# Layer 2's expert outputs are turned to rows by a DMA transpose of 16-bit halves, and leave one tile later

**Trace summary.** The page is one execution under the profiler, slowest core; times in us unless marked ns, Lnnn a source line. Parts: engine busy times, 40 slices in busy tenths (PEclk is TensorE's granted clock), DMA queues, the critical chain, the costliest instruction groups (busy, mean ns, idle before and its releaser), DMA issues. The chain is left out here.

```text
span 1842.5 us, 53814 instructions
## 1 busy us (share of the span) xinstructions
PE 1816.2 (99%) x15316; PEld 1796.1 (97%) x15316; DVE 1359.7 (74%) x3525; ACT 1197.5 (65%) x2533; POOL 857.1 (47%) x1019
## 2 busy tenths in 40 slices
PE   8999999999999999999999999999999999999998
PEld 7999999999999999999999999999999999999998
DVE  6778888888888777787777787877655555555555
ACT  4767777777777766666656666655666666666664
POOL 6467764467775444444434444444333333333333
PEclk9999999999999999999999999999999999999999
DMA  8245442145452422122162212272211115241111
GB/s 328 104 157 188 163 158 76 59 150 189 167 176 100 135 73 64 51 54 57 54 183 52 57 54 55 54 191 52 65 46 46 46 46 180 76 146 46 46 46 35
DMA packets 246842, 185.47 MB, mean 101 GB/s; under 512 B 177429, under 2 KB 204180, under 8 KB 243168
## 3 DMA queue, kind: packets, MB, share of 16 engines
q1 hardware_dynamic: 221440, 133.74, 25.5%
q0 software_dynamic: 25312, 50.64, 7.7%
HBM read 71.79 MB, written 87.59 MB: 87 GB/s over the span
## 5 line engine op out<-in xcount | busy, mean ns | idle before, releaser
L1746 DVE SCALAR_TENSOR_TENSOR h_lo<-psum,h_hi 128x512 fp32r<-128x512 f32 x800 | 549.4, 689 | 321.1 <-ACT h_hi L1534 315.6
L1534 ACT ACTIVATE h_hi<-psum 128x512 fp32r<-128x512 f32 x800 | 477.0, 596 | 428.0 <-PE psum L1321 425.8
L1027 POOL DMA_INDIRECT out<-rows x200 | 196.7, 984 | 366.5 <-DVE rows L1767 328.7
L433 POOL DMA_INDIRECT y_bucket<-kv_store,place x200 | 197.3, 986 | 351.9 <-DVE place L386 295.1
L1321 PE MATMUL psum<-x_hi,w_split 128*128 128x256 f32 x1600 | 332.9, 284 | 5.1 <-DMA w_split<-w_table 3.3
L1321 PE MATMUL psum<-x_hi,w 128*128 128x256 f32 x1600 | 332.1, 283 | 4.3 <-DMA w<-w_table 3.5
L1338 PE MATMUL psum<-h_hi,w 128*128 128x256 f32 x1600 | 304.9, 276 | 0.6 <-DVE h_lo L1746 0.6
L433 POOL DMA_INDIRECT x_bucket<-rows,place x192 | 190.9, 994 | 232.3 <-DVE place L386 152.4
L1321 PEld LDWEIGHTS psum<-x_hi,w_split 128*128 128x128 f32 x1600 | 265.2, 188 | 6.0 <-issue 4.9
L1321 PEld LDWEIGHTS psum<-x_hi,w 128*128 128x128 f32 x1600 | 263.8, 188 | 5.0 <-issue 3.3
L1338 PEld LDWEIGHTS psum<-h_hi,w 128*128 128x128 f32 x1600 | 255.8, 188 | 0.7 <-DVE h_lo L1746 0.7
(11 more groups left out here) (178 smaller groups left out, 4377.9 us busy)
## 6 DMA issues: line engine op xcount, KB each, us to landing
w_table<-w_split SPq DMA_DIRECT2D x64, 512.0 KB, 3.8
w_raw<-in_moe_w SPq DMA_DIRECT2D x64, 256.0 KB, 4.6
kv_store<-in_kv SPq DMA_DIRECT2D x24, 512.0 KB, 10.8
q_in<-in_q SPq DMA_DIRECT2D x48, 256.0 KB, 2.7
w<-w_table SPq DMA_DIRECT2D x12, 1024.0 KB, 7.1
w_split<-w_table SPq DMA_DIRECT2D x8, 1024.0 KB, 6.6
kv_hi<-w_table SPq DMA_DIRECT2D x5, 1024.0 KB
y_bucket<-kv_store,place POOLq DMA_INDIRECT x200, 2.3
```

Source lines behind the costliest of these rows:

```text
L433: nc.gpsimd.indirect_dma_start(r.bucket[:, :], bass.IndirectOffsetOnAxis(r.place[:, g, s:s + 1], 0), r.rows[:, g, s, :], None, bounds_chec ...
L1027: nc.gpsimd.indirect_dma_start(out[:, :], bass.IndirectOffsetOnAxis(rows[:, g, s, ID:ID + 1], 0), rows[:, g, s, 0:D].bitcast(F32), None, b ...
L1534: nc.scalar.activation(h_hi[:, p, :], bank[p][:, :], ACT.Relu).then_inc(h_hi_done, 1)
L1746: nc.vector.scalar_tensor_tensor(h_lo[:, p, :], bank[p][:, :], 0.0, h_hi[:, p, :].bitcast(F32), ALU.max, ALU.subtract).then_inc(h_lo_done, 1)
```

**Old kernel.**

| what | value |
|---|---|
| time, median of 3 | 1843.78 us (1843.34 to 1844.65) |
| the profiled execution | 1844.29 us, its span 1842.5 us |
| mean granted TensorE clock | 0.998 of full speed |
| busy in 20 us of layer 2, mean of eight such stretches | TensorE 20.00 us, VectorE 11.77, ScalarE 12.71, GpSimd 6.89 |
| step from one matmul of 256 columns to the next in layer 2 | 0.11 to 0.12 us |
| one tile in layer 2 | 5.73 us |
| ScalarE's join of x, 512 halves (L1521) / eviction L1542 | 0.78 us / 0.385 us |
| issue of x's DMA transpose on SyncE's queue (L773) | 1.22 us |
| the last tile's rows are in `rows` (end of L1767) | 1835.9 us |

**Reference program.**

```python
def _moe2_ref(x, w_gate, w_output_gate, w1, w2):     # layer 2; E = 8, D = 128, F = 1024
    probs = softmax(x @ w_gate); e_idx = argmax(x @ w_gate)
    gate_w = probs[arange(N), e_idx]
    eom = 1.0 / (1.0 + exp(-(x @ w_output_gate)))
    for e in range(E):
        mask = e_idx == e
        h = maximum(x[mask] @ w1[e], 0.0)
        ye = h @ w2[e]
        out[mask] = gate_w[mask, None] * eom[mask, e, None] * ye
```

**Modification.** In layer 2 ScalarE now takes the result out of bank 4 as 16-bit halves, all low ones and then all high ones, into `y_halves`. A DMA transpose within SBUF, issued by SyncE, writes them turned into `y_turned`. VectorE joins the halves to float32 in `y_whole` and multiplies by the gate in a second instruction. This stands at tile c - 2 in VectorE's order where the rows of tile c - 1 stood. TensorE's turn is left to layer 1. The load of the tags is parted from the load of x and comes two tiles later, and the load of x waits for `x_joined` in place of `row_step`.

```diff
@@ -231,6 +231,9 @@
         x_halves = sb("x_halves", [P, 4, 2, BLOCK], U16)
         tags = sb("tags", [P, 4, SUB, PITCH - D], I32)
         x_whole = w_raw[:, 0, 0:2 * BLOCK].rearrange("p (k t) -> p k t", k=2)
+        y_halves = w_raw[:, 0, 2 * BLOCK:4 * BLOCK].bitcast(U16).rearrange("p (k t) -> p k t", k=2)
+        y_turned = w_raw[:, 1, 0:2 * BLOCK].bitcast(U16).rearrange("p (k r d) -> p k r d", k=2, d=D)
+        y_whole = w_raw[:, 1, 2 * BLOCK:3 * BLOCK].rearrange("p (s d) -> p s d", d=D)
         psum = ctx.enter_context(nc.psum_tensor("psum", [P, 8, 512], F32))
         bank = [psum[:, n, :] for n in range(8)]
...
@@ -653,6 +656,9 @@
         x_in = [sem(f"x_in{k}") for k in range(4)]
         tags_in = [sem(f"tags_in{k}") for k in range(4)]
         x_joined = sem("x_joined")
+        y_in = [sem(f"y_in{k}") for k in range(2)]
+        y_joined = sem("y_joined")
+        load_go = sem("load_go")
         x_hi_done = sem("x_hi_done")
         x_lo_done = sem("x_lo_done")
         up_done = sem("up_done")
...
@@ -765,21 +771,44 @@
                     with sp.Fori(first + LAG + E, first + HALF - n) as i:
                         iteration(i, n, None, False)
-                def load_x(i, c, layer, k):
+                def row_of(i, c, layer):
                     index = i * UNROLL + c - layer.first
                     at = layer.row0[0:1, index:index + 1] if isinstance(i, int) else layer.row0[0:1, bass.ds(index, 1)]
-                    row = sp.value_load(at, min_val=0, max_val=E * STRIDE)
-                    sp.dma_start_transpose(x_halves[:, c % 4],
-                                           layer.r.bucket[bass.ds(row, BLOCK), 0:D].bitcast(U16)).then_inc(x_in[k], 16)
-                    sp.dma_start(tags[:, c % 4], layer.r.bucket[bass.ds(row, BLOCK), D:PITCH]
+                    return bass.ds(sp.value_load(at, min_val=0, max_val=E * STRIDE), BLOCK)
+
+                def load_x(i, c, layer, k):
+
+                    sp.dma_start_transpose(x_halves[:, k], layer.r.bucket[row_of(i, c, layer), 0:D].bitcast(U16)) \
+                        .then_inc(x_in[k], 16)
+
+                def load_tags(i, c, layer, k):
+
+                    sp.dma_start(tags[:, k], layer.r.bucket[row_of(i, c, layer), D:PITCH]
                                  .rearrange("(s p) c -> p s c", p=P)).then_inc(tags_in[k], 16)
                 def next_x(i, c, n):
+
+                    if live(i, c, limit[0], UNROLL):
+                        wait(sp, x_joined, i, UNROLL, c - 3)
+                        sp.sem_inc(load_go, 1)
+                        load_x(i, c, layer_of(i, c, n), c % 4)
+
+                def next_tags(i, c, n):
                     if live(i, c, limit[0], UNROLL):
                         wait(sp, row_step, i, RS * UNROLL, RS * (c - 3))
-                        load_x(i, c, layer_of(i, c, n), c % 4)
+                        sp.sem_inc(load_go, 1)
+                        load_tags(i, c, layer_of(i, c, n), c % 4)
+
+                def turn_y(i, c, n):
+
+                    if layer_of(i, c, n).n == 2 and live(i, c, limit[0], UNROLL):
+                        wait(sp, yT_done, i, UNROLL, c + 1)
+                        sp.sem_inc(load_go, 1)
+                        wait(sp, y_joined, i, UNROLL, c - 1 - TILES)
+                        sp.sem_inc(load_go, 1)
+                        sp.dma_start_transpose(y_turned[:, c % 2], y_halves[:, c % 2]).then_inc(y_in[c % 2], 16)
                 def first_w(layer, c, m):
...
@@ -829,9 +858,11 @@
                     for c in range(UNROLL):
                         if at(i, c, EARLY - 3) or at(i, c, TILES + EARLY - 3):
                             ready(plan1 if n == 1 else plan2)
+                        turn_y(i, c - 1, n)
                         sel = opens(i, c + 2, n)
                         next_w(i, c + 2, n, sel, 0)
                         next_x(i, c + 3, n)
+                        next_tags(i, c + 1, n)
                         next_w(i, c + 2, n, sel, 1)
                         if at(i, c, TILES - 3 * UNROLL):
                             early(plan2, layers[2])
...
@@ -869,14 +901,19 @@
                         next_w(TIT - 2, c + 2, 1, sel, 0)
                         next_x(TIT - 2, c + 3, 1)
                         if c:
-                            wait(sp, row_step, TIT - 2, RS * UNROLL, RS * c)
+                            wait(sp, x_joined, TIT - 2, UNROLL, c)
                             load_x(TIT, c - 1, layers[2], c - 1)
+                        next_tags(TIT - 2, c + 1, 1)
+                        if c == UNROLL - 1:
+                            wait(sp, row_step, TIT - 2, RS * UNROLL, RS)
+                            load_tags(TIT, 0, layers[2], 0)
                         next_w(TIT - 2, c + 2, 1, sel, 1)
                     limit[0] = 2 * TILES
                     for k in range(UNROLL):
-                        for loaded in (x_in, tags_in):
-                            sp.wait_ge(loaded[k], 16 * (TIT - 1 + (k < 3)))
-                            sp.sem_inc(loaded[k], 16)
+                        sp.wait_ge(x_in[k], 16 * (TIT - 1 + (k < 3)))
+                        sp.sem_inc(x_in[k], 16)
+                        sp.wait_ge(tags_in[k], 16 * (TIT - 1 + (k < 1)))
+                        sp.sem_inc(tags_in[k], 16)
                 for i in range(TIT, TIT + 3):
                     body(i, 2)
                 last = layers[2].last(sp, plan2)
...
@@ -1342,17 +1381,14 @@
                 def tile_rows(i, c, n):
-                    if tile_live(i, c):
+                    if layer_of(i, c, n).n == 1 and tile_live(i, c):
                         if at(i, c, 0):
                             pe.wait_ge(oT_done, NBLK)
                         wait(pe, yT_done, i, UNROLL, c + 1)
                         wait(pe, row_step, i, RS * UNROLL, RS * c)
                         for s in range(SUB):
                             part = oT[:, c % 2, s * P:(s + 1) * P]
-                            if layer_of(i, c, n).n == 1:
-                                ins = nc.tensor.matmul(rows_ps(2)[:, s, :], part, gates[1][:, :], start=True, stop=True)
-                            else:
-                                ins = nc.tensor.transpose(rows_ps(2)[:, s, 2 * E:], part, ident[:, :])
+                            ins = nc.tensor.matmul(rows_ps(2)[:, s, :], part, gates[1][:, :], start=True, stop=True)
                         ins.then_inc(row_done, 1)
                 def placed_by(pe, r, group):
...
@@ -1533,13 +1569,20 @@
                         wait(act, down_done, i, HP * UNROLL, HP * (c - 1) + p + 1)
                         nc.scalar.activation(h_hi[:, p, :], bank[p][:, :], ACT.Relu).then_inc(h_hi_done, 1)
-                def yT_out(i, c):
-                    if tile_live(i, c):
-                        if at(i, c, 0) or at(i, c, 1):
-                            act.wait_ge(r1.row_done, NBLK - 1 + c)
-                        wait(act, down_done, i, HP * UNROLL, HP * (c + 1))
+                def yT_out(i, c, n):
+                    if not tile_live(i, c):
+                        return
+                    if at(i, c, 0) or at(i, c, 1):
+                        act.wait_ge(r1.row_done, NBLK - 1 + c)
+                    wait(act, down_done, i, HP * UNROLL, HP * (c + 1))
+                    if layer_of(i, c, n).n == 1:
                         wait(act, row_done, i, UNROLL, c - 1)
                         nc.scalar.activation(oT[:, c % 2, :], bank[4][:, 0:BLOCK], ACT.Copy).then_inc(yT_done, 1)
+                    else:
+                        wait(act, y_in[c % 2], i, 32, 16 * (c // 2) - 16 * (TILES // 2))
+                        nc.scalar.activation(y_halves[:, c % 2].rearrange("p (k t) -> p k t", k=2),
+                                             bank[4][:, 0:BLOCK].bitcast(U16).rearrange("p (t k) -> p k t", k=2),
+                                             ACT.Copy).then_inc(yT_done, 1)
                 def tile_body(i, n):
                     for c in range(UNROLL):
...
@@ -1748,24 +1791,36 @@
                 def tile_rows_out(i, c, n):
-                    if tile_live(i, c):
-                        layer = layer_of(i, c, n)
+                    if layer_of(i, c, n).n == 1 and tile_live(i, c):
                         g, h = (c // 2) % 2, (c % 2) * SUB
                         wait(dve, row_done, i, UNROLL, c + 1)
-                        if layer.n == 1:
-                            to, into, skip = r2.rows, r2.pre[:, g, h:h + SUB], 0
-                            if not at(i, c, TILES - 1):
-                                wait(dve, r2.scattered[g][c % 2], i, 32, 32 * (c // 4))
-                        else:
-                            to, into, skip = rows, rows[:, g, h:h + SUB, 0:D].bitcast(F32), 2 * E
-                            if isinstance(i, int) and UNROLL * i + c < TILES + 4:
-                                dve.wait_ge(r1.scattered[g][c % 2], 32 * NGRP // 2)
```

(37 more changed lines are left out.)

**Forecast.** The prediction took TensorE's own work in layer 2 as the bound: 1843.8 less 21 for the turn, plus 4 for weight loads and 4.5 for the end, gives 1831.3 us; predicted 1831, range 1823 to 1843.

**Outcome.** Change in run time: +4.2%.

| what | before | after |
|---|---|---|
| time, median of 8 runs each | 1844.51 us (1843.34 to 1846.48) | 1922.23 us (1918.14 to 1924.33) |
| ratio, 95% interval | | 1.042 (1.0409 to 1.0432) |
| the profiled execution, its span | 1844.29 us, 1842.5 us | 1920.43 us, 1918.7 us |
| granted TensorE clock | 0.998 | 0.993 |

The change makes the kernel 4.2% slower, by 78 us. Here is the page of after: the busy times of the engines, the shares of the chain of waits by engine, and two of the costliest groups of instructions (busy us, mean ns of one | idle time before them, and what ended most of it).

A forecast was written before the change was run, and what follows sets the result against it.

The forecast's parts named there:

- TensorE alone set the time in layer 2: Layer 2: TensorE, 99% of the span and without a gap in eight 20 us stretches, sets the time; only its work counts.
- The sum: Whole kernel: 1843.8 - 21 + 4 + 4.5 = 1831.3 us, for the turn, the weight loads and the end.
- The turn on TensorE: Layer 2, two turns of L1355 on TensorE: removing them saves 20 to 23 us, taken as 21.
- y's transpose: Layer 2: issue 1.2 us and an estimated 3.5 us transpose fit, with the eviction, in about 9 us before VectorE needs the rows.
- ScalarE's eviction of 512 halves: Layer 2, ScalarE: eviction grows from 0.39 us to about 0.78 us, beside the path.
- VectorE's join: Layer 2, VectorE: a copy of 512 halves, estimated 0.6 us, fits a hole of 1.03 us ahead of h_lo.
- The loads of weights: Changes of experts: extra transposes share the 1 MB loads' queue and TensorE comes sooner; an estimated 4 us more waiting.
- The end: Last tile: rows pass eviction, issue, transpose and join before two scatters; last scatter starts 4 to 5 us later.
- The way to the other side: Layer 2: transpose landing 10 us or more after issue delays h_lo and TensorE over 0.3 us a tile; about 1855 us; slower 0.10.

**Why the prediction was wrong.**

The main cause is that SyncE, the engine that issues the transfers, became the slowest. Its instructions took 6.47 us a tile, where TensorE needed 5.73 us before and, with its turn gone, needs 5.4 to 5.7. SyncE never waited between 1300 and 1500 us, where it had waited a mean of 1.36 us a tile. Moving only the tags' load and its register load to GpSimd, with every transfer kept, took the kernel from 1922.2 to 1827.4 us.

- The prediction held that TensorE alone set the time in layer 2, so that only its own work counted. This was true of the kernel before, where TensorE had no gaps in its quiet stretches. With one unused register load a tile added on SyncE, that kernel took 1846.3 us, and with three 1873.1, against 1842.6 beside them. Taken over to the kernel after, this is the step that failed. The sum checked ScalarE, VectorE and the DMA's latency against a tile. It counted the transpose's issue of 1.2 us as a part of that latency, but not as time of the engine that issues, and put SyncE's longer round at nothing. SyncE does not appear among the busy times of the page, since issuing is not counted as busy; its slack shows in the waits on its queue, 47.7 us in 200 us. 5.73 less 1.36 is 4.4 us. The transpose's issue of 1.23 us and a second register load (0.27 us and about 0.3 us around it) bring this to 6.2; the remaining 0.3 us of the 6.47 go, by estimate, to the waits and signals around both.
- The turn on TensorE was to be worth 20 to 23 us, taken as 21. This was about right: with y's transpose left out (and with it the output of layer 2) and the rest of the change kept, the kernel took 1822.8 us, 22 us under the kernel before beside it. That is a net figure, the end of the kernel and the waits for weights included.
- ScalarE's eviction of 512 halves was to take 0.78 us and VectorE's join an estimated 0.6 us, both beside the path. The place was right: both were in the run of 1822.8 us, and there TensorE waited for that eviction 0.2 us in all. In the changed kernel it waited for it 18.1 us, in 47 tiles, because ScalarE came to it late from its wait for x. The sizes were smaller, 0.57 to 0.60 us and 0.45 us.
- y's transpose was to land in time, after 1.2 us of issue and an estimated 3.5 us. It did: VectorE waited for it 7.1 us in all of layer 2, five times. For the last tile the issue starts at 1910.13 us and VectorE's join at 1912.66, so issue and landing together took 2.5 us and not 4.7.
- The loads of weights were to cost an estimated 4 us more, by traffic on the queue. In the changed kernel TensorE waited for w_split 17.8 us and not 3.3, but with the tags on GpSimd, and all transfers made, 5.0 us. So what is left for the traffic is about 2 us, and the rest came with SyncE's lateness: in the kernel before with three register loads a tile added, and no transfer, this wait rose to 9.9 us as well.
- The end was to grow by an estimated 4.5 us. The last scatter now starts 6.76 us after the start of the last eviction (1916.12 and 1909.36), where it started 3.74 us after it (1838.24 and 1834.50), so it is 3.0 us later. From that eviction to the end of the span it is 9.3 us, against 8.0, so 1.3 us. The term was too large by some 3 us.
- The way to the other side was named as a transpose that lands 10 us or more after its issue, so that VectorE holds up TensorE by over 0.3 us in every tile, which would give about 1855 us. (Over 100 tiles 0.3 us are 30 us, so from 1831 us this would be 1861.) The kernel did become slower, but by another mechanism: what held up the tile was x, on ScalarE, 119.4 us, and y only 7.1.

With the tags on GpSimd the kernel took 1827.4 us, and the sum had said 1831. Once SyncE is relieved, the sum thus comes within 4 us. Two of its terms were too large: with 22 us for the turn, 2 for the weights and 1.3 for the end it would give an estimated 1825 us, and it had no term for the 5.4 us that ScalarE still waited for x.

**What to carry to other kernels.**

Before a transfer is added to a loop, add up the loop of the engine that issues it: issues, register loads, branches and the waits around them, per round, against the round of the engine that sets the time. Its slack is the waiting that the trace shows on its queue (here 1.36 us a tile, and the change asked for 2.1). Once that is used up, a load that stands three tiles ahead in the program still came late here; a deeper prefetch was not tried, but it would leave the issuing engine's round as long as it is. If the slack is short, hand a transfer to an engine with room before giving up the change.

**What the runs showed of the hardware.**

A DMA transpose of 128x512 halves within SBUF cost its queue 1.23 us to issue in the changed kernel, about as much as that of 256x256 halves from device memory (1.20), and three times a plain transfer of tags (0.40). A register load from SBUF, 0.27 us in the trace, cost 0.5 to 0.6 us of SyncE's stream with the work around it. ScalarE read 512 halves from PSUM, with a stride at the source, in 0.57 to 0.60 us, and 512 halves from SBUF, with a stride at the destination, in 0.78; no run tells whether the memory or the layout makes the difference.

The step from one matmul of 256 columns to the next was not the same everywhere at a granted clock of 1.00. From 1400 to 1500 us 18 of them took 2.04 us in the kernel without y's transpose and 2.12 us in the one with the tags on GpSimd, so that a tile took 5.44 and 5.65 us. From 1700 to 1800 us both took 5.43 us a tile. What makes the difference stays open.

In the changed kernel the granted clock was 0.91 from 1300 to 1320 us, where TensorE was busy 16.21 us of 20, and 0.91 from 1560 to 1600 us, where it was busy 30.90 us of 40. From 1400 to 1500 us, with TensorE busy 94% of the time, it was 1.00, the level of 2.4 GHz, and a tile still took 6.46 us. So the clock is not the cause; over the whole execution it fell only from 0.998 to 0.993.
